# Transposing q and k on VectorE from the seventh head pair on, a third buffer for the narrow h, and another order of stages

### What is the reference?

```python
# q, k, v: (4, 8, 576, 64); factor 4; scale 1/8
q_d, k_d, v_d = means of q, k, v over groups of 4 tokens
out_d     = softmax(scale * q_d @ k_d.T) @ v_d                      # 144 x 144 per head
out_local = softmax(scale * q @ k.T where |i - j| < 4) @ v          # band of 7
x = (repeat(out_d, 4) + out_local) with the heads side by side      # (4, 576, 512)
u = x + real(fft(fft(x, axis=1), axis=2))
un = (u - mean(u)) / sqrt(var(u) + 1e-6)
x = u + relu(un @ w_ch1) @ w_ch2                                    # 512 -> 2048 -> 512
h = relu(x @ w_in)                                                  # 512 -> 1024
c = convolution of h over 3 tokens, per column, with conv_w
out = (h * sigmoid(c)) @ w_out
```

### Which lines change?

From pair 6 on (`FT = 6`) q and k are loaded into tiles of 128 x 576 by four transfers each, one for each 32 partitions, which put 32 features of 32 tokens beside each other; VectorE transposes the tile in blocks of 32 x 32 straight into `qkT` (`square_q`, `square_k`). For these ten pairs the TensorE transposes, ScalarE's copy of q and VectorE's copy of k are gone. The scale 1/8 moves into the mask (an addition becomes a multiply and add), and into the scale of the pooled exponential and of its maximum. The tile h has three buffers in place of two. `PLAN` is in another order throughout up to the wide stages; it has 39 warm matmuls before and after.

```diff
-    load_q.0 load_k.0 load_c.0 warm.9 flip_q.0 keep_q.0 load_q.1 pool_q.0 warm.3 flip_k.0 keep_k.0 load_k.1 pool_k.0
-    warm.3 score.0.0 load_vg.0 load_vw.0 score.0.1 mask.0.0 top_l.0.0 score_d.0 mask.0.1 exp_l.0.0 flip_q.1 top_l.0.1
...
+    load_q.0 warm.1 warm.1 warm.1 load_k.0 warm.1 warm.1 warm.1 warm.1 load_vg.0 warm.1 warm.1 load_c.0 warm.1
+    load_c.1 flip_q.0 warm.1 load_q.1 keep_q.0 warm.1 warm.1 warm.1 pool_q.0 flip_k.0 pool_v.0 warm.1 load_k.1
...
+    FT = 6
...
+    SQ = 32
+    BLOCKS = P // SQ
+    q_s = q.rearrange("b (c two) (j p) d -> (b c) two p j d", two=2, p=SQ)
+    k_s = k.rearrange("b (c two) (j p) d -> (b c) two p j d", two=2, p=SQ)
...
+        qk_at = top[0]
         qk_in = sb("qk_in", [QT, 2, NT, 2, Dh])
+        qk_blk = [nc.alloc_sbuf_tensor_at(f"qk_blk{w}", [P, S], F32, offset=qk_at + w * 4 * NT * 2 * Dh) for w in range(2)]
...
+        h_extra = [sb(f"h_extra{n}", [P, CT], F32R) for n in "HL"]
...
+        def h_tile(part, q, m):
+            slot = (MA * q + m) % 3
+            return h_extra[part][:] if slot == 2 else (hH, hL)[part][:, slot, :]
...
+        def landed(n):
+            return 16 * BLOCKS * (n + 1 - FT)
...
             def load_q(n):
+                if n >= FT:
+                    if n > FT:
+                        sp.wait_ge(q_kept, n)
+                    else:
+                        sp.wait_ge(q_flipped, n)
+                    for i in range(BLOCKS):
+                        sp.dma_start(square_rows(0, i), squares(q_s, n, i)).then_inc(q_landed, 16)
+                    return
...
+            def square_rows(which, i):
+                return qk_blk[which][SQ * i:SQ * i + SQ, :].rearrange("p (j a) -> p j a", a=SQ)
+
+            def squares(src, n, i):
+                h, part = divmod(i, 2)
+                return src[n][h][:, :, SQ * part:SQ * part + SQ]
...
             def flip_p(n, g):
 
                 pe.wait_ge(l_normed, 2 * n + g + 1)
-                if n + 1 < NP:
+                if n + 1 < FT:
                     pe.wait_ge(k_kept, n + 2)
                 else:
-                    pe.wait_ge(pd_kept, n)
+                    at_least(pe, pd_kept, n)
...
-                if name == "flip_q":
+                if name == "flip_q" and args[0] < FT:
...
-                nc.scalar.mul(halves(0), T[:, :, 0:HS], SCALE).then_inc(q_kept, 1)
+                nc.scalar.copy(halves(0), T[:, :, 0:HS]).then_inc(q_kept, 1)
...
-                                                bias=ntop_d[n % 2][:, i:i + 1], scale=1.0 / FACTOR**2,
+                                                bias=ntop_d[n % 2][:, i:i + 1], scale=SCALE / FACTOR**2,
...
+            def square_q(n):
+                dve.wait_ge(q_landed, landed(n))
+                dve.wait_ge(scored, 2 * n)
+                dve.wait_ge(q_pooled, n)
+                nc.vector.transpose(qkT[:, 0, :], qk_blk[0][:]).then_inc(q_kept, 1)
+
+            def square_k(n):
+                dve.wait_ge(k_landed, landed(n))
+                dve.wait_ge(scored, 2 * n)
+                dve.wait_ge(k_pooled, n)
+                nc.vector.transpose(qkT[:, 1, :], qk_blk[1][:]).then_inc(k_kept, 1)
...
-                nc.vector.tensor_tensor(prob[n % 2][:, group(g)].rearrange("p t k -> p (t k)"),
-                                        SC[:, g, 0:KW * len(TILES[g])],
-                                        band[:, group(g)].rearrange("p t k -> p (t k)"), ALU.add).then_inc(masked, 1)
+                nc.vector.scalar_tensor_tensor(prob[n % 2][:, group(g)].rearrange("p t k -> p (t k)"),
+                                               SC[:, g, 0:KW * len(TILES[g])], SCALE,
+                                               band[:, group(g)].rearrange("p t k -> p (t k)"),
+                                               ALU.mult, ALU.add).then_inc(masked, 1)
...
-                nc.vector.tensor_scalar(ntop_d[n % 2][:], pooled_tops(n), -1.0 / FACTOR**2, None,
+                nc.vector.tensor_scalar(ntop_d[n % 2][:], pooled_tops(n), -SCALE / FACTOR**2, None,
...
-                nc.scalar.activation(hH[:, m % 2, :], bank[0][:, 0:CT], ACT.Relu).then_inc(hH_ok, 1)
+                nc.scalar.activation(h_tile(0, q, m), bank[0][:, 0:CT], ACT.Relu).then_inc(hH_ok, 1)
```

More of the change, by code:

```diff
@@ L117 @@
[L117 to L146, removed]
@@ new lines @@
+    invert.3.0 fold.1 flip_q.4 centre_w1.0.0 warm.1 keep_q.4 pooled.2 centre_w1.0.1 keep_up.2 flip_k.4
+    round_w1.0.0 warm.1 load_k.5 warm.1 keep_k.4 warm.1 exp_l.3.1 weigh.2.0 load_w2.0.3 score.4.0 join.2.0
+    load_vg.4 score.4.1 pool_k.4 weigh.2.1 invert.3.1 mask.4.0 norm_l.3.0 warm.1 load_vw.4 join.2.1 norm_l.3.1
+    flip_p.3.0 top_l.4.0 pool_q.4 exp_l.4.0 norm_d.3 flip_p.3.1 mask.4.1 score_d.4 fold.2 load_q.5 top_l.4.1
+    keep_p1.3 wmeans.0.1 keep_p0.3 exp_l.4.1 top_d.4 low_w1.0.0 exp_d.4 flip_pd.3 centre_w1.0.2 warm.1 keep_pd.3
@@ new lines @@
+    warm.1 invert.4.0 invert.4.1 flip_q.5 centre_w1.0.3 pooled.3 norm_l.4.0 load_q.6 keep_q.5 norm_l.4.1
+    keep_up.3 pool_q.5 weigh.3.0 norm_d.4 flip_k.5 join.3.0 fold_d.0.0 load_k.6 keep_k.5 weigh.3.1 pool_k.5
+    score.5.0 flip_p.4.0 join.3.1 mask.5.0 score_d.5 keep_p0.4 score.5.1 top_l.5.0 top_d.5 pool_v.4 warm.1
+    warm.1 keep_k.6 flip_p.4.1 exp_d.5 flip_pd.4 mask.5.1 keep_q.6 keep_p1.4 exp_l.5.0 fold.3 load_q.7 score.6.0
+    score.6.1 keep_pd.4 fold_s.0 load_vg.5 pooled.4 fold_d.0.1 load_vw.5 weigh.4.0 fold_q.0.0 feat.0.0.0
@@ new lines @@
+    seq.0.1.1 top_d.6 seq.0.2.0 keep_qs.0.1 exp_d.6 mix.0.1 flip_p.5.1 seq.0.2.1 keep_p1.5 invert.6.0 invert.6.1
+    flip_pd.5 norm_l.6.0 keep_qs.0.2 mix.0.2 seq.0.3.0 norm_d.6 keep_pd.5 keep_q.7 round_w1.0.2 seq.0.3.1
+    norm_l.6.1 keep_k.7 mix_p.0.2 pooled.5 keep_qs.0.3 weigh.5.0 mix.0.3 flip_p.6.0 keep_up.5 mix_p.0.3
+    score.7.0 join.5.0 pool_q.7 score.7.1 keep_p0.6 weigh.5.1 fold.4 round_u.0.0 round_u.0.1 flip_p.6.1
+    round_u.0.2 load_vw.7 low_u.0.0 round_u.0.3 flip_pd.6 low_u.0.1 keep_p1.6 join.5.1 round_w1.0.3 expand.0.0
@@ new lines @@
+    low_u.0.2 mask.7.0 keep_pd.6 load_k.8 low_u.0.3 pool_k.7 relu.0.0 score_d.7 split.0.0 load_q.8 mask.7.1
+    expand.0.1 top_l.7.0 top_l.7.1 top_d.7 contract.0.0 fold.5 relu.0.1 exp_d.7 split.0.1 contract.0.1 exp_l.7.0
+    low_w1.0.1 exp_l.7.1 keep_k.8 pooled.6 weigh.6.0 pool_k.8 expand.0.2 keep_q.8 keep_up.6 join.6.0 load_q.9
+    invert.7.0 weigh.6.1 relu.0.2 split.0.2 join.6.1 pool_q.8 expand.0.3 low_w1.0.2 load_vg.7 load_vw.8
+    contract.0.2 invert.7.1 relu.0.3 low_w1.0.3 load_k.9 score.8.0 split.0.3 score.8.1 mask.8.0 norm_l.7.0
@@ new lines @@
+    score_d.8 mask.8.1 norm_l.7.1 expand.0.4 top_d.8 norm_d.7 pool_v.7 flip_p.7.0 relu.0.4 flip_p.7.1 exp_d.8
+    keep_p0.7 contract.0.3 split.0.4 keep_p1.7 keep_k.9 fold.6 load_k.10 flip_pd.7 low_w2.0.2 expand.0.5
+    keep_pd.7 pooled.7 relu.0.5 weigh.7.0 split.0.5 top_l.8.0 expand.0.6 keep_up.7 top_l.8.1 join.7.0 low_w2.0.3
+    weigh.7.1 relu.0.6 exp_l.8.0 contract.0.4 load_vw.9 join.7.1 split.0.6 fold.7 exp_l.8.1 expand.0.7 load_vg.8
+    round_u.1.0 contract.0.5 fold_d.1.1 round_u.1.1 round_u.1.2 round_u.1.3 relu.0.7 invert.8.0 fold_d.1.0
@@ new lines @@
+    contract.0.6 invert.8.1 low_u.1.0 split.0.7 contract.0.7 fold_s.1 low_u.1.1 fold_q.1.0 feat.1.0.0 low_u.1.2
+    low_u.1.3 feat.1.1.0 fold_d.1.2 expand.1.0 keep_cos.1.0 keep_cos.1.1 feat.1.2.0 relu.1.0 fold_q.1.1
+    feat.1.0.1 split.1.0 keep_cos.1.2 feat.1.1.1 keep_sin.1.0 turn.1.0 feat.1.2.1 keep_sin.1.1 expand.1.1
+    keep_sin.1.2 turn.1.1 pool_v.8 seq.1.0.0 relu.1.1 split.1.1 seq.1.0.1 pool_k.9 keep_q.9 expand.1.2
+    keep_qs.1.0 norm_l.8.0 load_vg.9 mix.1.0 norm_l.8.1 seq.1.1.0 seq.1.1.1 norm_d.8 flip_p.8.0 pool_v.9
@@ new lines @@
+    keep_qs.1.1 flip_p.8.1 mix.1.1 seq.1.2.0 keep_p1.8 relu.1.2 seq.1.2.1 keep_p0.8 seq.1.3.0 keep_qs.1.2
+    pool_q.9 load_vg.10 mix.1.2 load_q.10 flip_pd.8 keep_acc.0 seq.1.3.1 contract.1.0 split.1.2 keep_qs.1.3
+    keep_pd.8 mix.1.3 expand.1.3 score.9.0 relu.1.3 score.9.1 split.1.3 score_d.9 contract.1.1 top_d.9 keep_q.10
+    exp_d.9 expand.1.4 keep_k.10 load_q.11 pool_q.10 mask.9.0 top_l.9.0 pooled.8 mask.9.1 relu.1.4 weigh.8.0
+    pool_v.10 top_l.9.1 score.10.0 split.1.4 keep_up.8 exp_l.9.0 score.10.1 join.8.0 contract.1.2 exp_l.9.1
@@ new lines @@
+    invert.9.0 load_vg.11 norm_l.9.0 weigh.8.1 expand.1.5 load_vw.10 invert.9.1 mask.10.0 norm_l.9.1 top_l.10.0
+    norm_d.9 flip_p.9.0 mask.10.1 relu.1.5 flip_p.9.1 exp_l.10.0 join.8.1 load_k.11 mix_p.1.2 pool_k.10
+    contract.1.3 split.1.5 keep_p1.9 mix_p.1.3 expand.1.6 fold.8 contract.1.4 relu.1.6 split.1.6 top_l.10.1
+    keep_k.11 expand.1.7 round_u.2.0 keep_p0.9 load_k.12 round_u.2.1 low_u.2.0 score_d.10 low_u.2.1 relu.1.7
+    keep_q.11 round_u.2.2 contract.1.5 round_u.2.3 top_d.10 store_acc.0 load_q.12 invert.10.0 exp_d.10 low_u.2.2
@@ new lines @@
+    flip_pd.9 low_u.2.3 score.11.0 keep_pd.9 score.11.1 pool_q.11 mask.11.0 exp_l.10.1 contract.1.6 mask.11.1
```

(81 more changed lines are left out.)

105 lines of the change are left out of this document (20 added, 85 removed).

### What does the profiler show before the change?

The page is one execution under the profiler, slowest core; times in us unless marked ns, Lnnn a source line. Parts: engine busy times, 40 slices in busy tenths (PEclk is TensorE's granted clock), DMA queues, the critical chain, the costliest instruction groups (busy, mean ns, idle before and its releaser), DMA issues.

```text
span 802.6 us, 15132 instructions
## 1 busy us (share of the span) xinstructions
PE 791.8 (99%) x6020; PEld 706.7 (88%) x6020; DVE 440.0 (55%) x832; ACT 295.0 (37%) x851; POOL 273.8 (34%) x363
## 2 busy tenths in 40 slices
PE   8999999999999999999999999999999999999997
PEld 7779899999999998887888988888889899898996
DVE  6888876463854457475312231313138976486663
ACT  5757543463345212322311221222124433344332
POOL 3895873577355662220200731432401400000000
PEclk9999999999999999999999999999999999999999
DMA  8874422244050121012060110020100010200102
GB/s 179 224 189 120 92 61 50 67 93 93 16 133 19 49 85 53 1 44 88 2 220 3 34 58 8 1 66 0 66 1 1 2 53 1 66 1 2 53 1 66
DMA packets 79086, 47.36 MB, mean 59 GB/s; under 512 B 60176, under 2 KB 69416, under 8 KB 79016
## 3 DMA queue, kind: packets, MB, share of 16 engines
q1 hardware_dynamic: 77160, 42.01, 19.8%
q10 hardware_dynamic: 1856, 4.39, 1.5%
HBM read 37.99 MB, written 8.40 MB: 58 GB/s over the span
## 4 chain that ended last, share of the span: by engine, by line
PE 89%; POOL 5%; DMA 2%; DVE 1%; ACT 1%; issue 1%; SPq 0%; DVEq 0%; POOLq 0%; ACTq 0%
PE banks L919 17%; PE banks L898 17%; PE banks L1016 13%; PE banks L1033 12%; PE banks L860 7%; PE banks L876 7%; PE banks L819 4%; PE banks L688 2%; PE banks L761 2%; PE banks L788 1%; PE banks L674 1%; PE banks L721 1%; PE banks L745 1%; PE banks L707 1%; PE banks L733 1%
## 5 line engine op out<-in xcount | busy, mean ns | idle before, releaser
L1463 DVE SCALAR_TENSOR_TENSOR hw<-banks,hw 128x512 fp32r<-128x512 f32 (+1 forms) x40 | 25.5, 638 | 143.0 <-ACT hw L1160 143.0
L898 PE MATMUL banks<-unw,w1bH 128*128 128x512 f32 (+1 forms) x320 | 90.7, 368 | 0.0
L919 PE MATMUL banks<-hw,w2bH 128*128 128x512 f32 (+1 forms) x320 | 90.7, 368 | 0.0
L1160 ACT ACTIVATE hw<-banks 128x512 fp32r<-128x512 f32 (+1 forms) x40 | 22.2, 555 | 148.7 <-PE banks L898 148.6
L1016 PE MATMUL banks<-x2H,wiL 128*128 128x288 f32 x256 | 75.4, 295 | 0.0
L1016 PE MATMUL banks<-x2L,wiH 128*128 128x288 f32 x256 | 75.4, 295 | 0.0
L1016 PE MATMUL banks<-x2H,wiH 128*128 128x288 f32 x256 | 75.4, 294 | 0.0
L1821 POOL TENSOR_TENSOR accw<-accw,rstd_bc 128x512 f32<-128x512 f32 (+1 forms) x20 | 23.2, 1184 | 130.7 <-DVE accw L1480 50.5
L898 PEld LDWEIGHTS banks<-unw,w1bH 128*128 128x128 f32 x320 | 58.1, 189 | 10.0
L919 PEld LDWEIGHTS banks<-hw,w2bH 128*128 128x128 f32 x320 | 58.0, 189 | 10.0
L898 PE MATMUL banks<-unw,w1bL 128*128 128x512 f32 (+1 forms) x160 | 58.9, 368 | 0.0
(11 more groups left out here) (200 smaller groups left out, 2086.3 us busy)
## 6 DMA issues: line engine op xcount, KB each, us to landing
...
```

What stands on the lines that cost most here:

```text
L898: last = nc.tensor.matmul(wide_bank(m)[:, width(k)], w[wp][:, t, P * m:P * m + P], unw[:, SLOT[t], xp, width(k)], start=(t == 0 and i == 0 ...
L919: last = nc.tensor.matmul(acc_bank(d)[:, width(k)], w[wp][:, m, P * d:P * d + P], h_wide(p)[:, m % 2, xp, width(k)], start=(m == 0 and i = ...
L1160: nc.scalar.activation(h_wide(p)[:, m % 2, 0, cols], wide_bank(m)[:, cols], ACT.Relu).then_inc(hwH_ok, 1)
L1463: nc.vector.scalar_tensor_tensor(h[:, m % 2, 1, cols], wide_bank(m)[:, cols], 0.0, h[:, m % 2, 0, cols].bitcast(F32), ALU.max, ALU.subtrac ...
```

### How long did it take before?

| | before |
|---|---|
| time, median of 3 runs | 804.83 us (804.76 to 805.02) |
| span of the profiled execution | 802.6 us |
| device time of the profiled execution | not recorded; its span is 2.2 us under the median time |
| VectorE busy | 440.0 us (55%) |
| ScalarE busy | 295.0 us (37%) |
| GpSimd busy | 273.8 us (34%) |
| chain that ended last | TensorE 89%, GpSimd 5%, DMA 2% |

### What was predicted before the run?

The prediction took TensorE to bound the kernel where the change acts: 804.8 - 10.4 (transposes) - 1 (opening) + 1 (new waits) = 794.4 us, between 791 and 800 us, with a 0.88 chance of faster.

### Faster or slower?

Change in run time: +0.19%.

| | before | after |
|---|---|---|
| time, median of 20 runs each, in turn on one chip | 805.12 us (804.06 to 806.2) | 806.22 us (803.45 to 810.5) |
| ratio, 95% interval | | 1.0019 [1.0010, 1.0028] |
| span of the profiled execution, its time | 802.6 us | 803.6 us, 805.82 us |
| mean granted TensorE clock in it | 1.000 | 0.995 |

The kernel became 0.2% slower, where 1.3% faster was forecast. Its times spread three times as wide as before, and they follow the clock: the two shortest, 803.45 and 803.73 us, had a mean granted clock of 0.997, the longest, 810.5 us, had 0.988. The runs of the kernel before that stand beside the experiments had 0.997 to 1.000.

What follows compares the result with a forecast made beforehand.

Steps and rivals of the forecast that it cites:

- The transposes that leave TensorE: On TensorE, ten pairs lose two transpose stages each: 20 x 0.52 = 10.4 us off.
- VectorE takes them in its slack: On VectorE, little more than half busy: twenty transposes replace ten k copies, 754 ns each, 7.5 us more work.
- The strongest way to the other side: Transposes in VectorE's queue ahead of splits TensorE needs: twenty waits of 754 ns, 15.1 us, 809.5 us; slower: chance 0.07.
- The opening: First 40 us, TensorE idle 3.5 us: new order wins back 1 us; 1 us allowed for new TensorE waits.
- The third buffer of h: At the tile h: a third buffer wins little, since TensorE hardly waits there; no size given.

### Why was the prediction wrong?

The main cause of the measured outcome: the transposes did free TensorE of 9.5 us, and the new order of stages gave most of them back in the first 80 us, a stretch in which VectorE transposes almost nothing yet. There TensorE is idle for 11.2 us in place of 4.95, and 4.6 of the 6.2 us more are its own waits on q and k, which come late in the one queue that issues the loads; behind the long one of these waits its granted clock is 0.50 from 25 to 31 us. That the order does it, and not the new transposes by themselves, shows in the changed kernel with all stages in the order of before: there TensorE was idle for 5.98 us of the first 80.

**The transposes that leave TensorE (forecast: 20 stages at 0.52 us, 10.4 us off).** Right, and 0.9 us too large. By the distances between starts the transposes of q and k cost 17.09 us before and 7.55 after, 9.5 us less, and 10.0 and 10.1 us less in two variants of the changed kernel.

**VectorE takes them in its slack (forecast: 754 ns each, as the copy).** Right with the new order. A transpose takes 768 ns; VectorE's busy time grew from 440.0 to 445.9 us, by 5.9 us where 7.5 were forecast; behind the first 80 us TensorE is idle for 1.38 us in place of 0.71. On this the Trainium skill, "Vector Engine (DVE) Microarchitecture Reference", section 3.8, says that the engine's transpose keeps up one element per cycle in every lane; the trace fits this in so far as 768 ns is within 2% of the 754 ns that the copy of as many elements took; no row here counts cycles.

**The strongest way to the other side (forecast: transposes stand ahead of the split, 20 waits, 809.5 us).** That holds for an order that the change doesn't have. With the transposes but the whole order of before, the kernel took 806.56 us: its opening was nearly that of before, but behind 80 us TensorE was idle for 6.73 us, and four waits, up to 1.8 us long and 4.4 us together, were on the low part of h. They were four and not twenty. A transpose of 0.77 us stood ahead of the split in each, never alone: in two of them with the fold of a head pair, in two with work on the scores. So the old order loses the gain in the middle, the new order doesn't.

**The opening (forecast: the new order wins an estimated 1 us of 3.5 us idle, and 1 us goes to new waits).** This is the step that failed, in sign and size. The window of before said that TensorE stood for 3.5 us of the first 40 us at full clock, and the prediction took that as a loss that an order can only make smaller. In its place the first 80 us lost 6.2 us more to idle time, and the other work of TensorE up to the wide stages, which the prediction took as fixed, grew by 4.1 us; a part of this is the lower clock, the rest lies mostly in the transposes of the probabilities.

- *The queue.* Ahead of k of the third pair stand two transfers of `w_ch2` of 512 KB each, q, the windows of v of two pairs and a group of v (`load_vw`, `load_vg`); k is issued at 20.51 us where it was issued at 12.40, and TensorE waits for it for 3.75 us, and once for q for 1.08. GpSimd waits 24.5 us on group loads of v, where it waited 0.5, and 6.2 us on VectorE's sums, where it waited 22.9; TensorE has no long wait on GpSimd from this as long as it stands on k itself.
- *No single load brings the gain back.* With k of the third pair moved up the kernel took 808.91 us: the wait on k was gone and one of 5.5 us on GpSimd's probabilities was there. With the first weights moved back it took 811.82 us: the first 40 us were nearly those of before and ScalarE then stood on the weights. With both moves it took 807.62 us, and with the whole first part of before, 812.86 us. The kernel before, given only the new order of loads, took 821.2 us beside 805 us.
- *Bytes are at most a part.* With the first two weight transfers cut to an eighth (the rest of these weights constant) the profiled execution kept the full clock and waited 0.5 us on k of the third pair, yet TensorE was still idle for 10.24 us of the first 80 us. The median fell by 1.6 us to 804.62, which noise does not set apart. With all eight transfers of the first half cut it was no better (805.62 us), and the kernel before with the same cut took 805.23 us, the same as without.
- *The clock.* Between 10 and 20 us the granted clock is 1.00, the level of 2.4 GHz; behind the wait of 3.75 us it is 0.75 and 0.91 in the next two windows of ten microseconds, a mix with the level of 1.2 GHz, which is all that is granted from 25 to 31 us; one score group takes 2.23 us in place of 1.32. The Trainium skill, "TensorE: Matmul & The Clock Gate", section "What's actually happening", says that a gate lets through all pulses or half of them, by how busy the engine has been; the trace agrees, with 1.00 before the wait and 0.50 behind it. What it cost in the profiled execution lies between two numbers from the trace. A clock of 0.91 over 40 us is 0.09 x 40 = 3.6 us of full-speed work lost at most. With two weight transfers cut, where the clock stayed full, the other work came out 285.78 - 284.11 = 1.7 us shorter. Over the twenty runs the time falls as the clock rises, and a straight line through them gives an estimated 803.2 us at a clock of 1.000: about 3 of the 806.2 us go with the clock, and without them the kernel would still be some 9 us above the forecast.

The range (791 to 800 us) was too narrow on its upper side for the same reason, and the prediction has no term for the clock. The changed kernel's runs spread from 803.45 us at a clock of 0.997 to 810.5 us at 0.988.

**The third buffer of h (forecast: wins little).** No run took it away by itself. In the changed kernel the longest wait on the low part of h is 0.8 us.

What stays open: no kernel here kept the 10 us, not even in a run at a clock of 1.000 (802.56 us with the order of before, 802.86 us with two weight transfers cut). With two weight transfers cut, 284.11 - 281.69 = 2.4 us more of other work than before is there at full clock; the transposes of the probabilities alone take 2.9 us more. With the order of before they took 0.2 us more, so the new order brings this; no run showed which of its stages does. And how many of the short gaps in the opening an order with its loads better placed would close was not shown.
